# Three changes in a fused attention and two-mixture kernel: loop order of the long layer's first chunk, the order of attention's first unit, and a maximum for each part of the tokens

**Profile.** One profiled execution on the slowest core, in us unless ns is written; L12 is line 12 of the kernel. 1 busy time (PEld: TensorE's weight loads), 2 busy tenths in 40 slices (PEclk: granted clock), 3 DMA queues, 4 the chain that ended last, 5 costly groups with the idle time before them and its releaser, 6 DMA issues.

```text
span 1089.5 us, 18920 instructions
## 1 busy us (share of the span) xinstructions
PE 1078.8 (99%) x7791; PEld 880.8 (81%) x7791; DVE 482.5 (44%) x945; ACT 312.3 (29%) x674; POOL 8.4 (1%) x20
## 2 busy tenths in 40 slices
PE   9999999999999999999999999999999999999998
PEld 8899964576788888888888888888888888888886
DVE  6888843424653443334334432433344333433332
ACT  5566531412122332222213221322222222221210
POOL 1000000100000000000000000000000000000000
PEclk9999999999999999999999999999999999999999
DMA  7676379947340110011001100110011001001111
GB/s 256 232 254 232 108 253 391 382 153 224 109 104 29 30 49 1 1 39 39 1 1 39 39 1 3 39 39 1 1 41 38 1 1 49 11 1 39 39 49 48
DMA packets 35348, 91.64 MB, mean 84 GB/s; under 512 B 5184, under 2 KB 5440, under 8 KB 35264
## 3 DMA queue, kind: packets, MB, share of 16 engines
q1 hardware_dynamic: 35264, 90.42, 24.6%
HBM read 82.02 MB, written 4.72 MB: 80 GB/s over the span
## 4 chain that ended last, share of the span: by engine, by line
PE 97%; DMA 1%; DVE 0%; issue 0%; ACT 0%; SPq 0%; POOL 0%; POOLq 0%
PE ps L1177 24%; PE ps L1176 24%; PE ps L1175 24%; PE pj L1157 6%; PE pj L837 4%; PE ps L868 4%; PE ps L899 3%; DMA w2first<-in_moe_w_dram 1%; PE ps L1110 1%; PE ps L1039 1%; PE ps L852 1%; PE pj L914 1%; PE ps L822 1%; PE ps L1070 0%; PE ps L890 0%; PE ps L926 0%
## 5 line engine op out<-in xcount | busy, mean ns | idle before, releaser
L1177 PE MATMUL ps<-w2hl,hsp 128*128 128x512 f32 x1152 | 452.1, 392 | 0.0
L1176 PE MATMUL ps<-w2hl,hsp 128*128 128x512 f32 x1152 | 450.6, 391 | 0.0
L1175 PE MATMUL ps<-w2hl,hsp 128*128 128x512 f32 x1152 | 449.2, 390 | 0.0
L757 DVE SCALAR_TENSOR_TENSOR hsp<-pj,hsp 128x384 fp32r<-128x384 f32 x382 | 190.8, 551 | 520.5 <-ACT hsp L495 520.4
L495 ACT ACTIVATE hsp<-pj 128x384 fp32r<-128x384 f32 x382 | 162.0, 492 | 647.5 <-PE pj L1157 647.5
L1177 PEld LDWEIGHTS ps<-w2hl,hsp 128*128 128x128 f32 x1152 | 216.2, 188 | 45.9
L1175 PEld LDWEIGHTS ps<-w2hl,hsp 128*128 128x128 f32 x1152 | 216.4, 188 | 43.1 <-DVE hsp L757 0.8
L1176 PEld LDWEIGHTS ps<-w2hl,hsp 128*128 128x128 f32 x1152 | 216.2, 188 | 42.0
L765 DVE SCALAR_TENSOR_TENSOR acc<-ps,p_cur,acc 128x512 f32<-128x512 f32 x126 | 93.5, 742 | 12.8 <-PE ps L1177 12.8
L1157 PE MATMUL pj<-ct,a_cur 128*128 128x384 f32 x288 | 68.2, 338 | 0.0
L1157 PEld LDWEIGHTS pj<-ct,a_cur 128*128 128x128 f32 x288 | 53.2, 187 | 9.4
(11 more groups left out here) (167 smaller groups left out, 498.8 us busy)
## 6 DMA issues: line engine op xcount, KB each, us to landing
wslot<-in_moe_w_dram SPq DMA_DIRECT2D x68, 512.0 KB, 6.5
w1late<-in_moe_w_dram SPq DMA_DIRECT2D x56, 256.0 KB, 5.2
w2raw<-in_moe_w_dram SPq DMA_DIRECT2D x56, 256.0 KB, 2.7
vb<-in_v_dram SPq DMA_DIRECT2D x8, 650.0 KB, 4.0
qT<-in_q_dram SPq DMA_DIRECT2D x8, 576.0 KB, 3.7
out_dram<-acc SPq DMA_DIRECT2D x16, 256.0 KB, 2.0
kT<-in_k_dram SPq DMA_DIRECT2D x7, 576.0 KB, 6.2
a_all<-ast SPq DMA_DIRECT2D x28, 128.0 KB, 2.3
```

Source lines behind the costliest of these rows:

```text
L757: V.scalar_tensor_tensor(out=hsp[par][:, 1, ft, :], in0=hidden_bank(n, ft)[:, :CH], scalar=0.0, in1=hsp[par][:, 0, ft, :].bitcast(FP32), o ...
L1175: M(ps[4 + tt][:, :], hi, w[:, 0, ft, :], start=(ft == 0), stop=False)
L1176: M(ps[4 + tt][:, :], hi, w[:, 1, ft, :], start=False, stop=False)
L1177: ins = M(ps[4 + tt][:, :], lo, w[:, 0, ft, :], start=False, stop=(ft == FT - 1))
```

**Old kernel.**

| what | value |
|---|---|
| median time | 1091.55 us |
| profiled execution, its own time and span | 1091.56 us, 1089.5 us |
| TensorE (PE), busy | 1078.8 us, 99% |
| VectorE (DVE), ScalarE (ACT), busy | 482.5 us (44%), 312.3 us (29%) |
| chain that ended last | PE 97%, DMA 1%; L1175, L1176, L1177 24% each (1152 products each) |
| DMA in slices 5 to 9 (27.2 us each, 109 to 245 us) | 108, 253, 391, 382, 153 GB/s |
| granted TensorE clock | 9 of 9 in every slice |

**Reference program.**

```python
# q, k, v: (4, 8, 576, 64); 32 slots = 8 experts x 4; N = 2304 tokens, D = 512, F = 1024
def phi(x):
    proj = einsum('bhsd,df->bhsf', x, w_phi)
    proj = proj - max(abs(proj), axis=-1)
    return concatenate([exp(proj), exp(-proj)], axis=-1)
kv = einsum('bhsf,bhsd->bhfd', phi(k), v);  z = sum(phi(k), axis=2)
x = (phi(q) @ kv) / (phi(q) . z + 1e-6)               # -> (N, D)
# soft mixture
logits = x @ moe_phi                                   # (N, 32)
d = exp(logits - logits.max(0)); d /= d.sum(0) + 1e-9  # softmax over tokens
slot_input = d.T @ x                                   # (32, D)
slot_out[e] = relu(slot_input[e] @ w1[e]) @ w2[e]      # four slots per expert
c = softmax(logits, axis=1);  x = c @ slot_out
# long layer: every token through every expert
p = exp(x @ w_gate - max); 8 times: rows even, columns even, times N/E
for e in range(8): out += p[:, e] * (relu(x @ w1b[e]) @ w2b[e])
```

**Modification.** Three parts. In the first unit of attention the middle group of k tiles is projected first, the kv products of each group follow as soon as its features are there, the second pair of heads gets a bank of its own, and the first unit's dummy transposes are gone. In the softmax over tokens the tokens are cut at 256 instead of 288 of 576, each part has its own maximum and its own sum in two banks, joined by two scales; the copies and transposes follow the parts. In the long layer's first chunk the F tile is the outer loop and the three token tiles the inner; the combine weights' transposes move to where dummy transposes stood, and the gate's and Sinkhorn's steps start one step later.

```diff
@@ -79,6 +81,11 @@
     return None, 0
+def tiles_of(u, which, g):
+
+    return (1, 0, 2)[g] if u == which == 0 else g
+
+
 def copies_of_xt(q, engine):
...
@@ -296,8 +306,9 @@
                 sp.dma_start(vb[:, :, :], v[u]).then_inc(v_loaded, 16)
             sp.dma_start(wphi[:, :], w_phi).then_inc(wphi_loaded, 16)
-            sp.dma_start(kT[:, :GT * P], k[0][:, :GT * P]).then_inc(first_loaded, 16)
-            sp.dma_start(kT[:, GT * P:], k[0][:, GT * P:]).then_inc(k_loaded, 16)
+            sp.dma_start(kT[:, GT * P:2 * GT * P], k[0][:, GT * P:2 * GT * P]).then_inc(first_loaded[0], 16)
+            sp.dma_start(kT[:, :GT * P], k[0][:, :GT * P]).then_inc(first_loaded[1], 16)
+            sp.dma_start(kT[:, 2 * GT * P:], k[0][:, 2 * GT * P:]).then_inc(k_loaded, 16)
             load_q(0)
             load_v(0)
...
@@ -442,21 +454,23 @@
                     A(xt_view(q), xt_psum(q), ACT.Copy).then_inc(xt_act, 1)
             act.wait_ge(cmax_found, 1)
-            A(ex_l[:, :S // 2], ps[4][:, :S // 2], ACT.Exp, bias=sm[:, 1:2], accum_out=sm[:, 2:3]).then_inc(d_exp, 1)
-            A(ex_l[:, S // 2:S], ps[5][:, :S // 2], ACT.Exp, bias=sm[:, 1:2], accum_out=sm[:, 3:4])
-            A(ex_l[:, S:S + LEFT], ps[5][:, S // 2 - LEFT:S // 2], ACT.Exp, bias=sm[:, 1:2]).then_inc(d_exp, 1)
-
-            A(lg[:, :S // 2], ps[4][:, :S // 2], ACT.Copy)
-            A(lg[:, S // 2:S], ps[5][:, :S // 2], ACT.Copy)
-            A(lg[:, S:S + LEFT], ps[5][:, S // 2 - LEFT:S // 2], ACT.Copy).then_inc(lg_act, 1)
+            A(ex_l[:, :CUT], ps[4][:, :CUT], ACT.Exp, bias=sm[:, 1:2], accum_out=sm[:, 2:3]).then_inc(d_exp, 1)
+            act.wait_ge(cmax_found, 2)
+            A(ex_l[:, CUT:S], ps[5][:, :S - CUT], ACT.Exp, bias=sm[:, 30:31], accum_out=sm[:, 3:4])
+            A(ex_l[:, S:S + LEFT], ps[5][:, BT * P - CUT:S - CUT], ACT.Exp, bias=sm[:, 30:31]).then_inc(d_exp, 1)
             act.wait_ge(cmax_spread, 1)
             act.wait_ge(cmax_stored, 1)
-            A(sm[:, 24:25], ps[1][:, 0:1], ACT.Exp, bias=sm[:, 0:1]).then_inc(group_scaled, 1)
-
-            act.wait_ge(spart_ready, 1)
+            A(sm[:, 24:25], ps[1][:, 0:1], ACT.Exp, bias=sm[:, 25:26])
+            A(sm[:, 31:32], ps[1][:, 0:1], ACT.Exp, bias=sm[:, 26:27]).then_inc(group_scaled, 1)
+
...
@@ -466,13 +480,18 @@
                 act.wait_ge(ht_ready, 2 * hf + 1)
                 A(hT[hf][:, 0:4, :], ps[2 * hf][:, :], ACT.Copy).then_inc(ht_act, 1)
-            for j, bank in enumerate((2, 3, 6, 7)):
-                act.wait_ge(ctt_ready, j + 1)
-                A(ct[:, 512 * j:512 * j + 512], ps[bank][:, :], ACT.Copy).then_inc(ct_act, 1)
+            def combine_stored(j, order):
+                act.wait_ge(ctt_ready, order)
+                A(ct[:, 512 * j:512 * j + 512], ps[COMBINE_BANKS[j]][:, :], ACT.Copy).then_inc(ct_act, 1)
+
+            combine_stored(3, 1)
             act.wait_ge(chunk_used, CHUNKS + 16)
             A(so[0][:, :], ps[4][:, :], ACT.Copy).then_inc(so_act, 1)
+            combine_stored(0, 3)
+            combine_stored(1, 4)
             act.wait_ge(st_ready, 2)
             A(st_view(1), st_psum(1), ACT.Copy).then_inc(st_act, 1)
+            combine_stored(2, 5)
...
                 if engine == "D" and q >= 3:
                     x_transposed(q)
             dve.wait_ge(lgp_ready, 1)
-            V.reduce_max(sm[:, 25:26], ps[4][:, :S // 2], AX.X)
+            link(V.reduce_max(sm[:, 25:26], ps[4][:, :CUT], AX.X))
+            V.tensor_scalar(sm[:, 1:2], sm[:, 25:26], -1.0, None, ALU.mult).then_inc(cmax_found, 1)
             dve.wait_ge(lgp_ready, 2)
-            link(V.reduce_max(sm[:, 26:27], ps[5][:, :S // 2], AX.X))
-            V.tensor_scalar(sm[:, 1:2], sm[:, 25:26], sm[:, 26:27], -1.0, ALU.max, ALU.mult).then_inc(cmax_found, 1)
+            link(V.reduce_max(sm[:, 26:27], ps[5][:, :S - CUT], AX.X))
...
             V.tensor_tensor(sm[:, 0:1], sm[:, 25:26], sm[:, 26:27], ALU.max).then_inc(cmax_stored, 1)
-            def full_tiles(dst, src):
-                return V.tensor_copy(dst[:, 0:BT * B, :].rearrange("p (g j) s -> p j g s", g=B), src[:, :].rearrange("p (j g s) -> p j g s", j=BT, g=B))
+            def two_tiles(dst, src, j):
+                return V.tensor_copy(dst[:, 0:BT * B, :].rearrange("p (g j) s -> p j g s", g=B)[:, j:j + 2],
...
             dve.wait_ge(dtok_ready, 1)
-            full_tiles(d_tok, ps[6]).then_inc(d_stored, 1)
+            two_tiles(d_tok, ps[6], 0).then_inc(d_stored, 1)
...
                             -1.0, None, ALU.mult).then_inc(cmax_negated, 1)
+            dve.wait_ge(dtok_ready, 2)
+            two_tiles(d_tok, ps[7], 2)
             left_tiles(d_tok, ps[7]).then_inc(d_stored, 1)
             dve.wait_ge(d_exp, 2)
             dve.wait_ge(group_scaled, 1)
-            V.scalar_tensor_tensor(out=sm[:, 28:29], in0=sm[:, 2:3], scalar=sm[:, 3:4], in1=sm[:, 24:25], op0=ALU.add, op1=ALU.mult).then_inc(group_summed, 1)
+            link(V.tensor_tensor(sm[:, 28:29], sm[:, 2:3], sm[:, 24:25], ALU.mult))
+            V.scalar_tensor_tensor(out=sm[:, 28:29], in0=sm[:, 3:4], scalar=sm[:, 31:32], in1=sm[:, 28:29], op0=ALU.mult, op1=ALU.add).then_inc(group_summed, 1)
             dve.wait_ge(dsum_ready, 1)
             link(V.tensor_scalar(sm[:, 29:30], ps[1][:, 8:9], 1e-9, None, ALU.add))
             link(V.reciprocal(sm[:, 29:30], sm[:, 29:30]))
             V.tensor_tensor(sm[:, 27:28], sm[:, 29:30], sm[:, 24:25], ALU.mult).then_inc(dsum_inverted, 1)
-
+            link(V.tensor_tensor(sm[:, 32:33], sm[:, 29:30], sm[:, 31:32], ALU.mult))
+
+            dve.wait_ge(spart_ready, 1)
+            dve.wait_ge(part_scaled, 1)
+            V.scalar_tensor_tensor(out=spart[:, :], in0=ps[3][:, :], scalar=sm[:, 32:33], in1=spart[:, :], op0=ALU.mult, op1=ALU.add).then_inc(spart_stored, 1)
             dve.wait_ge(sin_ready, 1)
-            V.tensor_copy(sinT[:, :, :], ps[3][:, :P].rearrange("p (k s) -> p k s", k=KT)).then_inc(sin_stored, 1)
+            V.tensor_copy(sinT[:, :, :], ps[0][:, :P].rearrange("p (k s) -> p k s", k=KT)).then_inc(sin_stored, 1)
             dve.wait_ge(ltok_ready, 1)
-            full_tiles(l_tok, ps[6])
+            two_tiles(l_tok, ps[6], 0)
+            two_tiles(l_tok, ps[7], 2)
...
@@ -824,16 +854,16 @@
             def project(u, which, g):
                 use = 2 * NG * u + NG * which + g
-                if u == which == g == 0:
-                    pe.wait_ge(first_loaded, 16)
-                elif g == (1 if u == which == 0 else 0):
+                if u == which == 0 and g < 2:
+                    pe.wait_ge(first_loaded[g], 16)
+                elif g == (2 if u == which == 0 else 0):
                     pe.wait_ge((k_loaded, q_loaded)[which], 16 * (u + 1))
                 if use >= 2:
                     pe.wait_ge(shifted, use - 1)
                 src = (kT, qT)[which]
                 for j in range(GT):
                     for r in range(2):
-                        rows, t = slice(64 * r, 64 * r + 64), GT * g + j
+                        rows, t = slice(64 * r, 64 * r + 64), GT * tiles_of(u, which, g) + j
                         ins = M(pj[use % 2][:, r, P * j:P * (j + 1)], src[rows, P * t:P * (t + 1)], wphi[rows, :], start=True, stop=True)
                 ins.then_inc(pj_ready, 1)
...
+            def kv_group(g):
+
+                pe.wait_ge(k_feat, g + 1)
+                if g == 0:
+                    pe.wait_ge(v_loaded, 16)
+                for r in range(2):
+                    for c in range(2):
+                        ins = kv_tiles(0, r, c, ((4, 3, 5), (0, 1, 2), (6, 7, 8))[g])
+                    if g == NG - 1:
+                        ins.then_inc(kv_ready, 1)
...
             keep_warm(12, ps[7])
             pe.wait_ge(wphi_loaded, 16)
-            for u in range(U):
-                prev = u > 0
+            for g in range(NG):
+                project(0, 0, g)
+            project(0, 1, 0)
+            kv_group(0)
+            project(0, 1, 1)
+            kv_group(1)
+            project(0, 1, 2)
+            t_shifted(0, 0)
+            kv_group(2)
+            for u in range(1, U):
                 project(u, 0, 0)
-                if prev:
-                    t_shifted(u - 1, 1)
+                t_shifted(u - 1, 1)
+                if u > 1:
                     kv(u - 1, 1, 1)
                 project(u, 0, 1)
-                if prev:
-                    t_shifted(u - 1, 2)
-                    numer(u - 1, 0)
+                t_shifted(u - 1, 2)
+                numer(u - 1, 0)
                 project(u, 0, 2)
-                if prev:
-                    numer(u - 1, 1)
-                    numer(u - 1, 2)
-                else:
-                    keep_warm(8, ps[6])
+                numer(u - 1, 1)
+                numer(u - 1, 2)
                 project(u, 1, 0)
-                if prev:
-                    numer(u - 1, 3)
-                else:
-                    keep_warm(8, ps[6])
+                numer(u - 1, 3)
```

(185 more changed lines are left out.)

38 lines of the change are left out of this document (21 added, 17 removed).

**Outcome.** The edit hardly moved the run time (+0.46%).

The kernel became slower: 1096.51 us (median of 20 runs, 1091.63 to 1099.45) against 1091.22 us (median of 20, 1089.66 to 1094.26), a ratio of 1.0046 with a 95% interval of 1.0038 to 1.0054. The forecast was 1087.6 us, between 1085.2 and 1090.0, and faster. (The ratios in this document are not the quotients of the medians.) The profiled execution of the changed kernel took 1097.94 us, with a span of 1095.7 us: 6.2 us more than the span before.

What follows compares the result with a forecast made beforehand. The prediction took TensorE to bound nearly all of the kernel, its work being 97% of the chain of waits. Gains of 2.2 (first unit), 1.8 (softmax) and 0 (opening chunk) summed to 4.0 us, so 1087.6 us, range 1085.2 to 1090.0.

Steps and rivals of the forecast that it cites:

- The step that failed: First unit of attention: its 24 dummy transposes were counted as time that kv products spread between the projections could use.
- The first unit: First unit of attention: kv products spread between the projections, about 2.2 us gained after ScalarE's kv evictions and first q features.
- the mis-sized term: First unit of attention: the next unit's first projection can start near 16 us instead of 18.88; about 2.2 us gained.
- The remnant of kv products: Second unit of attention: 1.38 us of the first unit's kv products fall into it; the change was to remove them.
- The maximum for each part: Softmax over tokens: the first half runs ahead, slot inputs come 2.3 us sooner, about 1.8 us of it gained.
- the weight stream: After the softmax over tokens: the nearly full stream gains only what it idled before its last slots were freed, about 1.8 us.
- The opening chunk: Long layer's first chunk: w2's split no longer paces it, worth about 1.0 us, against about 1.0 lost to copies; net 0.
- the forecast's fear: Opening chunk: all three sums finish together, so VectorE's copies stand between the next chunk's hidden tiles; about 1.0 us lost.
- the 4.0 us of the forecast: Whole kernel: the sum of first unit 2.2, softmax 1.8 and opening chunk 0, giving 1087.6 us.
- The way named for the other side: Strongest no-gain case: full weight stream gives nothing, bunched sums cost 2 us net; 1091.4 us; chance of within 0.2%: 0.15.

**Why the prediction was wrong.**

The main cause: the change left TensorE idle at places where dummy transposes or real products had kept it busy, and the granted clock fell from 2.4 to 1.2 GHz in four stretches, at 10, 24, 208 and 232 us, while real products ran. With 47 dummy transposes put into the idle stretches, and no wait taken away, the kernel took 1091.82 instead of 1096.51 us, 4.7 of the 5.3 us by which the change was slower, and its profile shows a granted clock of 1.00 in all four. The changed kernel's own 20 executions point the same way: the nine with a mean granted clock of 0.995 took 1095.85 to 1099.45 us, the one with 0.999 took 1091.63.

- The step that failed: the forecast took the first unit's 24 dummy transposes for time that real work could have, and it had no term for what idle time does to TensorE's clock, neither there nor in the opening chunk. What TensorE did before each fall: it idled 0.92 us ahead of the one at 10 us, where eight dummies had stood; 0.54 and 1.10 us ahead of the one at 24; 0.83 us at the one at 208, where four dummies had stood; and 0.82 us ahead of the one at 232. Two more waits, 1.04 us ahead of the first fall and 0.97 ahead of the third, were in the kernel before too, as 0.77 and 0.99 us at full clock. With its 24 dummies left out, the kernel before fell to half clock from 9 to 17 us as well, though at 1091.61 us no slowdown can be told.
- Idle of this length doesn't bring a fall each time. With dummies put into the opening alone, the profile's first unit idled 1.48 and 0.92 us and kept its full clock. What a filler changes is how often the clock falls: averaged over single executions the granted clock is 0.9961 in the changed kernel and 0.9994 with all idle filled.
- The Trainium skill, page "TensorE: Matmul & The Clock Gate", section "What's actually happening", says that the throttled clock is the default and that activity releases it. The traces agree in that the granted clock was 0.50 or 1.00 and that every fall stood behind idle stretches; which level is the default no run here shows. The same page of the Trainium skill, section "HAM oscillation — how this bites in real kernels", says that a kernel whose matmuls wait for data between bursts is throttled again and again; here it was once or twice in each of two regions.
- The first unit, forecast at 2.2 us faster, gains nothing even at full clock. From VectorE's first maximum to the second unit's kv products it took 23.82 us before, 26.80 in the changed kernel, and 24.36 and 24.48 us in two kernels with the new order and its clock held by dummies. The forecast let the next unit's first projection start near 16 us; with the clock held it starts at 18.18 us, and TensorE has no gap to close between 11.00 us and that start. The three groups of kv products take 2.04, 1.62 and 1.62 us there; a start at 16 us would have left them about 3.1 us in all, an estimate from these rows. That is the mis-sized term. The remnant of kv products, 1.38 us, is gone from the second unit, but waits for ScalarE's q features, 0.54 and 1.10 us in the changed kernel, have come in its place.
- The maximum for each part was forecast at 2.3 us, 1.8 of it kept. The mechanism was right and the size wrong: the stretch from the last logits to the slot products went from 12.43 to 11.55 us, 0.88 us, the same in every kernel that had it. The first token products start 1.7 us sooner after the second maximum's start (3.40 us before, 1.68 now), but three transposes, 0.55 us together, now stand behind them. What was gained was not lost to the weight stream, as the forecast had it for 0.5 us: from the slot layer's products to those just ahead of `a_all` it took 38.10 us before and 37.99 after. The 1.3 us of transposes moved out of that part did turn into a wait for the stream, 1.47 us at the last chunk instead of 0.29.
- The opening chunk, forecast at no net change, lost 3.9 us (107.45 to 111.35 us, between the products just ahead of `a_all` and the steady chunks). Of these 3.1 us go when the idle stretches there are filled (108.27), and with the old opening put back alone the part takes 107.42 us and the kernel 1093.61. About 0.85 us is left to the new loop at full clock, with whatever the filling transposes overran; the forecast's fear that VectorE's bunched copies stand between the next chunk's hidden tiles is not what stands ahead of the last fall. VectorE itself idled 1.11 us there, up to 229.02, waiting for ScalarE's high parts of those tiles; TensorE's wait of 0.82 us ends at 229.63 behind VectorE's first low part, and the next copy comes only at 230.42.
- The sum, by the profiled executions: first unit +3.0, softmax -0.9, opening +3.9, slot layers -0.1, together +5.9 of 6.2 us. The other 0.3 us lie in parts that the change doesn't touch, the later units (123.3 to 122.5 us) and the steady chunks (778.3 to 779.4 us); over all eight profiles these spread from 121.2 to 123.3 and from 778.3 to 779.4 us. At full clock, by the profile of the kernel with all idle filled, the parts are +0.5 (from the first maximum), -0.9, +0.9 and +0.1, together +0.6 us, where the medians differ by 0.65: without the falls the three changes and their fillers are worth about nothing, not the 4.0 us of the forecast.
- The way named for the other side, a full weight stream and bunched sums at 1091.4 us, was not what happened: at full clock neither cost more than 1 us.

Not settled: why the changed kernel with the old first unit put back took 1095.0 us in four runs, though by the trace that unit is no slower than the new one filled with dummies (a kernel of 1093.3 us). Single executions differ in where and how often the clock falls. Their mean granted clocks, 0.9963 and 0.9977, put 1.6 us of lost full clock between the two, which may be most of it.

**What to carry to other kernels.**

Before a dummy transpose is counted as time to be saved, and before an order that lets TensorE wait is counted as free, ask what the granted clock does then: a place where TensorE only waits may have to be filled, and real work that is to take the place of the filler must be there in time, or idle comes instead. Where TensorE's work in a stretch is paced by another engine, a fall of the clock costs little (0.94 us for 3.41 us of lost clock in one kernel here); where TensorE itself is the pace, it costs nearly all of it (3.1 of 3.41 us). And take the time of a group of products from its row in the profile, not from the number of calls in the source.

**What was not expected of the hardware.**

Idle stretches of 0.5 to 1.1 us each, with real work between them, stood ahead of the falls of the granted clock to half, though none is long. They didn't bring a fall each time, and whether it fell differed between executions: the changed kernel's 20 runs lie between 1091.63 and 1099.45 us with mean granted clocks of 0.999 to 0.994. The 64 runs of the kernel before lie between 1089.6 and 1095.84 us; of the 44 whose clock is on record none is below 0.998.
